# Attention's query-state products on the other half of the output rows, in turn with the U products

## The diff under test

Y1 and Y of half `e` now land on partition half `1 - e` of `pY`, and the final store takes the halves in the opposite order. The Y1 products are no longer ahead of U: two U products and two Y1 products are issued in turn, after the waits for the inverse (`s_p`) and for the masked key products (`s_q`) that U alone had. The second `turn` moves behind the Y products on TensorE, and its copy on ScalarE behind the copies of Y; `logits_out` moves behind the copies of U.

```diff
--- before.py
+++ after.py
@@ -386,13 +386,11 @@
                     turn(2 * c - 2)
                 if c + 4 < NC:
                     diagonal(c + 4)
-                if c:
-                    logits_out(2 * c - 2)
                 for p in range(2):
                     act.wait_ge(s_uf, 2 * c + p + 1)
                     nc.scalar.copy(U[:, :, p], pieces(pB[:, p, 0:DM])).then_inc(s_u, 1)
                 if c:
-                    turn(2 * c - 1)
+                    logits_out(2 * c - 2)
                 act.wait_ge(s_df, c + 1)
                 for p in range(2):
                     nc.scalar.copy(St[:, :, p], pieces(pS[:, p, 0:DM])).then_inc(s_se, 1)
@@ -403,6 +401,8 @@
                         act.wait_ge(s_st[h % 4], h // 4 * 32)
                     nc.scalar.copy(xs[:, h % 4].rearrange("p (two x) -> p two x", two=2),
                                    pY[:, :, a * 4 * D:a * 4 * D + 4 * D]).then_inc(s_y, 1)
+                if c:
+                    turn(2 * c - 1)
                 if c + 1 < NC:
                     z_out(c + 1)
                     first_block(c + 1)
@@ -611,26 +611,24 @@
                     turn(2 * c - 2)
 
                 pe.wait_ge(s_r, 2 * c + 2)
-                for u in order:
-                    for e in range(2):
-                        ins = nc.tensor.matmul(pY[half(e), parity(u), place(u)], kq[half(e), sk, u, C:2 * C],
-                                               own(St, half(e), u), start=(u in (0, 4)), stop=False,
-                                               skip_group_check=True)
+                pe.wait_ge(s_p, c + 1)
+                pe.wait_ge(s_q, min(2 * c + 10, 2 * NC))
+                with_q = [(u, e) for u in order for e in range(2)]
+                for p in range(2):
+                    solved = [(u, t) for u in order if parity(u) == p for t in range(2)]
+                    for i in range(0, NP, 2):
+                        for u, t in solved[i:i + 2]:
+                            ins = nc.tensor.matmul(pB[half(t), p, place(u)], P[half(t), c % PRING, u],
+                                                   own(R, half(t), u), start=True, stop=True)
+                        if i + 2 == NP:
+                            ins.then_inc(s_uf, 1)
+                        for u, e in with_q[p * NP + i:p * NP + i + 2]:
+                            ins = nc.tensor.matmul(pY[half(1 - e), parity(u), place(u)], kq[half(e), sk, u, C:2 * C],
+                                                   own(St, half(e), u), start=(u in (0, 4)), stop=False,
+                                                   skip_group_check=True)
                 ins.then_inc(s_y1, 1)
                 if c:
                     logit(2 * c - 2)
-
-                pe.wait_ge(s_p, c + 1)
-                pe.wait_ge(s_q, min(2 * c + 10, 2 * NC))
-                for p in range(2):
-                    for u in order:
-                        for t in range(2):
-                            if parity(u) == p:
-                                ins = nc.tensor.matmul(pB[half(t), p, place(u)], P[half(t), c % PRING, u],
-                                                       own(R, half(t), u), start=True, stop=True)
-                    ins.then_inc(s_uf, 1)
-                if c:
-                    turn(2 * c - 1)
 
                 pe.wait_ge(s_ks, c + 1)
                 pe.wait_ge(s_u, 2 * c + 2)
@@ -644,10 +642,12 @@
                 pe.wait_ge(s_y1, c + 1)
                 for u in order:
                     for e in range(2):
-                        ins = nc.tensor.matmul(pY[half(e), parity(u), place(u)], QA[tokens(u, e), sk, u, 1],
+                        ins = nc.tensor.matmul(pY[half(1 - e), parity(u), place(u)], QA[tokens(u, e), sk, u, 1],
                                                own(U, tokens(u, e), u), start=False, stop=(u in (11, 15)),
                                                skip_group_check=True)
                 ins.then_inc(s_yf, 1)
+                if c:
+                    turn(2 * c - 1)
                 if c + 5 < NC:
                     gram(2 * c + 10)
                 if c + 1 < NC:
@@ -1200,7 +1200,7 @@
                     sp.wait_ge(s_ob, t * 4 + j + 2)
                     for e in range(2):
                         rows = slice(e * HALF, e * HALF + HALF)
-                        sp.dma_start(out_d[(t * 4 + j) // 2, (t * 4 + j) % 2, e], ob[j][rows]).then_inc(s_st[j], 16)
+                        sp.dma_start(out_d[(t * 4 + j) // 2, (t * 4 + j) % 2, 1 - e], ob[j][rows]).then_inc(s_st[j], 16)
             for j in range(4):
                 sp.wait_ge(s_st[j], NG2 * 32 + 16)
```

## The program it belongs to

```python
def _attn_ref(q, k, v, beta):          # (4, 8, 768, 48), float32
    k_n = k / (norm(k) + 1e-6)
    for t in range(S):
        y[:, :, t] = einsum('bhd,bhde->bhe', q[:, :, t], state)
        v_old = einsum('bhde,bhd->bhe', state, k_n[:, :, t])
        state = state + beta_t * einsum('bhd,bhe->bhde', k_n[:, :, t], v_t - v_old)

x = attn_out as (3072 tokens, 384)
x = _moe_ref(x, w_skip, w_gate, w1, w2)     # each token: skip, or one of 8 experts
out = (silu(xn @ w_gate) * (xn @ w_val)) @ w_out    # xn = rms-normed x
```

## Where the time went without the edit

| what | us |
|---|---|
| median of 3 runs | 986.69 |
| lowest, highest | 981.12, 995.84 |
| span of the profiled execution | 992.0 |
| PE busy in it | 842.3 |
| DVE busy in it | 471.9 |
| ACT busy in it | 354.8 |
| Y1 products, L616, PE busy | 28.4 |

### One profiled run, no edit

The page is one execution under the profiler, slowest core; times in us unless marked ns, Lnnn a source line. Parts: engine busy times, 40 slices in busy tenths (PEclk is TensorE's granted clock), DMA queues, the critical chain, the costliest instruction groups (busy, mean ns, idle before and its releaser), DMA issues. The chain is left out here.

```text
span 992.0 us, 22731 instructions
## 1 busy us (share of the span) xinstructions
PE 842.3 (85%) x9706; PEld 751.8 (76%) x9706; DVE 471.9 (48%) x881; ACT 354.8 (36%) x619; POOL 129.8 (13%) x148
## 2 busy tenths in 40 slices
PE   3064989899983379999909999999999999999996
PEld 3053877778872279999908888888888888888886
DVE  5958885889205436666615443223223223223222
ACT  3032544554542145555524442232142142142111
POOL 3040330312100224253410000000000000000000
PEclk9567776986886679999968999999999999999999
DMA  8323343522214386656621002002002001001001
GB/s 296 154 73 116 120 152 110 178 77 74 83 35 160 149 323 223 237 192 232 228 83 32 1 1 64 1 1 64 1 0 64 0 0 32 0 0 32 1 1 32
DMA packets 28817, 89.80 MB, mean 91 GB/s; under 512 B 4128, under 2 KB 16544, under 8 KB 26048
## 3 DMA queue, kind: packets, MB, share of 16 engines
q1 hardware_dynamic: 26304, 81.13, 23.9%
q0 software_dynamic: 2432, 7.47, 2.4%
HBM read 71.29 MB, written 17.30 MB: 89 GB/s over the span
## 5 line engine op out<-in xcount | busy, mean ns | idle before, releaser
L1358 PE MATMUL pg<-xT,wg 128*128 128x512 f32 x648 | 165.0, 398 | 1.7 <-DVE xT L1290 1.7
L1342 PE MATMUL po<-wo,hh 128*128 128x384 f32 x864 | 163.7, 337 | 0.1
L1358 PE MATMUL pv<-xT,wv 128*128 128x512 f32 x648 | 159.4, 390 | 0.0
L1300 DVE TENSOR_TENSOR hf<-pv,sil 128x512 f32<-128x512 f32 x72 | 49.8, 691 | 227.8 <-PE pv L1358 200.9
L1342 PEld LDWEIGHTS po<-wo,hh 128*128 128x128 f32 x864 | 153.2, 188 | 5.6 <-DVE hh L1302 0.4
L1358 PEld LDWEIGHTS pv<-xT,wv 128*128 128x128 f32 x648 | 122.4, 189 | 26.3
L1358 PEld LDWEIGHTS pg<-xT,wg 128*128 128x128 f32 x648 | 121.1, 190 | 26.4 <-DVE xT L1290 3.0
L1249 ACT CAST hh<-hf 128x512 fp32r<-128x512 f32 x72 | 44.7, 621 | 152.5 <-DVE hf L1300 152.5
L1245 ACT ACTIVATE sil<-pg 128x512 f32<-128x512 f32 x72 | 43.2, 600 | 151.0 <-PE pg L1358 150.9
L1092 PE MATMUL ph<-xh,w1h 128*128 128x256 f32 x576 | 72.6, 288 | 2.1 <-DVE xh L1041 2.1
L1092 PEld LDWEIGHTS ph<-xh,w1h 128*128 128x128 f32 x576 | 72.2, 197 | 2.5 <-issue 2.5
(11 more groups left out here) (181 smaller groups left out, 1014.6 us busy)
## 6 DMA issues: line engine op xcount, KB each, us to landing
w1s<-in_w SPq DMA_DIRECT2D x9, 1536.0 KB, 6.9
w2s<-in_w SPq DMA_DIRECT2D x9, 1536.0 KB, 6.2
kq<-in_kq SPq DMA_DIRECT2D x24, 512.0 KB, 4.9
kn<-in_ktok SPq DMA_DIRECT2D x12, 384.0 KB, 4.2
vt<-in_vtok SPq DMA_DIRECT2D x12, 384.0 KB, 3.7
ktok<-in_ktok SPq DMA_DIRECT2D x12, 384.0 KB, 3.8
x_gather<-xs SPq DMA_DIRECT2D x24, 192.0 KB, 2.3
x_next<-xs SPq DMA_DIRECT2D x24, 192.0 KB, 2.8
```

Of the source, the lines that this page charges most:

```text
L1300: v.tensor_tensor(hf[:], pv[f % 2][:], sil[:], ALU.mult).then_inc(s_hf, 1)
L1342: ins = nc.tensor.matmul(po[j][:, 0:DM], a[:, j * 128:(j + 1) * 128], w[:, f, :], start=(f == 0 and n == 0), stop=(f == K2 - 1 and n == 2))
L1358: ins = nc.tensor.matmul(ps[:], a[:, k, c], x[:, k, :], start=(k == 0 and n == 0), stop=(k == KD - 1 and n == 2))
```

## Expected

TensorE, almost without a gap in attention's chunks, was taken as the bound. Per chunk 2.0 + 0.1 - 1.2, near 0.9 us, at low clock 1.5 to 2; over twelve chunks about 12 us, giving 975 us, range 964 to 986.

## Timing with the edit

Run time went up by 1.2%.

| | before | after |
|---|---|---|
| median, us | 984.97 (4 runs) | 997.68 (4 runs) |
| lowest, highest | 981.12, 995.84 | 990.33, 1000.07 |
| ratio of the times | | 1.0124, 95% interval 1.0078 to 1.0169 |
| span of the profiled execution | 992.0 | 998.3 |
| PE busy in it | 842.3 | 822.6 |

The kernel is 1.2% slower, within 2%, and outside the range that was forecast (964 to 986). TensorE is busy 19.7 us less in the profiled execution, and the kernel still ends later. Some executions of a kernel come out over 1.5% above its fastest one at a lower granted clock, and the ratios, as well as the times given for the last two experiments, leave these out.

What follows compares the result with a forecast made beforehand.

Steps and rivals of the forecast that it cites:

- Y1 and U on four quarters: In attention's chunks, Y1 and U issued in turn take about 2.1 us instead of 4.1, 2.0 us less per chunk.
- The new waits give back: Ahead of Y1, TensorE idles about 1.2 us in chunks that form key products, about 1.1 us in late ones.
- Beyond these gaps nothing in the loop costs more: Per chunk at full clock the net was 2.0 + 0.1 - 1.2, near 0.9 us, without a further loss term.
- VectorE may keep back part: In the early chunks VectorE is nearly full and may keep back part of the gain; no size given.
- Low clock makes the saving larger: In attention's chunks at low clock the net gain is some 1.5 to 2 us, against near 0.9 at full clock.
- The transposes that move cost nothing: In each chunk the transpose that moves back costs nothing more.
- the logit product covers the copy of U: The logit product covers U's copy, so the 0.20 us wait ahead of the state products goes.
- The way to the other side: New gaps of over 1 us per chunk lower the clock, late chunks lose several us each: about 1010 us; chance 0.04.

Runs made afterwards that it cites:

- the last two experiments: The kernel before with one wait moved ahead of Y1: for the masked key products, 1002.7 us, ratio 1.0182; for the inverse, 1001.82 us, ratio 1.0176.

## Afterwards

### Why the prediction was wrong

The main cause of the measured outcome is the two waits (for ScalarE's copy of the inverse and for VectorE's masking of the key products) that now stand ahead of Y1. In the kernel before Y1 (the products of the queries and the state) ran, 2.07 us a chunk, while they were pending. With only these waits moved and all else as before, the kernel took 1017.4 us against 988.3, 2.5% more (interval 1.6 to 3.5%). With half of Y1 put back ahead of them in the changed kernel the time was that of the kernel before, 988.6 us, ratio 0.9985. By themselves the waits cost 25 to 29 us in the timed runs, and the idle time that they opened directly ahead of Y1 was 13.7 us in the profiled one; the forecast counted only such idle time.

Point by point (U are the products with the inverse, and the phase is Y1 and U together):

- *Y1 and U on four quarters of TensorE's array take 2.1 us instead of 4.1 on two.* Right. 128 records took 2.09 us in a chunk at full clock, and over the loop the phase fell from 57.9 to 31.6 us, 26.3 us less where 24 were forecast at full clock. The Trainium skill, page "TensorEngine Tiling (Array Packing)", section "Key Properties", says that different tiles can load weights and multiply in parallel; the trace agrees, with 128 records on four quarters in the time that 64 took on two.
- *The new waits give back about 1.2 us a chunk in the chunks that form key products, 1.1 in the late ones, some 14 us in all.* The gaps directly ahead of the phase had that size: 30.9 us over the loop against 16.0 us, 14.8 us more. In part this was luck, since they did not come evenly. Most were 1.2 to 1.6 us, but in the third and fourth chunk TensorE waited 3.27 and 3.02 us, as VectorE came to the masking late, and the long wait of the second chunk shrank from 13.41 to 12.05 us.
- *Beyond these gaps nothing in the loop costs more.* This is the step that failed: the sum had no term for the rest of the loop, only the remark that VectorE may keep back part. In the profiled runs PE's other idle time rose by 7.2 us and its other work, the same instructions, took 10.1 us longer, so -26.3 + 14.8 + 7.2 + 10.1 = +5.8 us stands where the forecast had about -12. The run with only the two waits moved shows the same from the other side: the gaps ahead of Y1 grew by 13.7 us, and the kernel took 25 us (by the ratio) to 29 us (by the medians) longer. Its profiled loop grew by 19.0 us, 11.4 of them idle time and 7.6 the same instructions taking longer, with the mean clock of the loop at 0.79 instead of 0.82. Part of the waiting is an echo between the engines: in that run VectorE stood 5.34 us waiting for late key products of PE, then reached the next masking late, and PE waited 2.45 us for it. Over the loop VectorE waited 30.1 us for key products there against 18.3 us before.
- *Low clock makes the saving larger.* The saving in the phase yes; but all other work was priced as if its clock would stay. PE's other instructions in the loop took 142.1 us before and 152.2 us after, with the loop's clock at 0.82 and 0.77. With the changed order on the old two quarters they took 138.3 us at 0.83. So the four quarters save 24.8 us in the phase and bring only 12.7 us in the medians (1010.4 against 997.7), and about 6.5 us by the ratios to the kernel before (1.019 and 1.0124). The Trainium skill, page "TensorE: Matmul & The Clock Gate", section "What's actually happening", has it that "the default state is throttled, and activity releases the throttle"; the granted clock of these two sets of runs agrees in direction, 0.897 with the phase spread on two quarters and 0.888 with it packed on four, but the runs of the kernel before range from 0.889 to 0.906 by themselves, so this is no proof.
- *The transposes that move cost nothing, and the logit product covers the copy of U.* Held in the chunk that was read: PE went from Y1 and U to the logit product and to the state products with no gap in which it waited for ScalarE. Over the loop the waits for the copy of U fell from 2.2 to 0.6 us. What the moved transposes do to the time was not measured by itself.
- *The way to the other side, with 0.04 for slower by over 2%: the gaps lower the clock and the time is about 1010 us.* The clock of the profiled loop did fall, from 0.82 to 0.77, and the kernel became slower. But closing the gaps does not undo it: with five products that nobody reads put into each gap, the kernel took 1002.1 us with a mean clock of 0.892 (0.80 in the loop), no better than the changed kernel's 997.7 us at 0.888.

The two waits don't divide: the wait for the masking alone cost 1.8% (0.9 to 2.7), that for the inverse alone 1.8% (1.1 to 2.4). What remains open is why the loop's other work ran at a lower clock, and how the 25 to 29 us of the moved waits split in the timed runs between idle time and clock, since the split above comes from one profiled run of each kernel. How much the moved transposes give or take is open too.

### What to carry to other kernels

Before a phase is fused with a later one, list what the later one waits for, and which work lies over that wait now: here 2.07 us of Y1 a chunk hid two waits, and losing the cover cost 25 to 29 us by itself, about twice the 14 us of idle time that it opened directly ahead of Y1. Keep enough of the independent work in front of the wait to last until it ends; half of Y1 was enough to win the loss back. And where the granted clock moves between its two levels, price a change over the full loop, other work included: here 26.3 us saved in one phase came with 10.1 us more for the instructions around it.

### What the runs showed of the hardware

Sixty-four float32 64x48 products (128 records) took 2.09 us in turn on four quarters of the array, and half as many took 2.07 us on two quarters.

The same instructions outside the Y1 and U phase took 138.3 us at a mean granted clock of 0.83 with that phase on two quarters, and 152.2 us at 0.77 with it on four, in one profiled run each. The clock's two levels are 1.2 and 2.4 GHz, and more of the second loop was spent at the lower one. Whether the packing did that is not shown: with both waits early and two quarters the loop's clock was 0.79, and with half of Y1 ahead of the waits and four quarters it was 0.79 too. Filling 1.2 us gaps with full-array products moved the mean clock of the runs by only 0.004, and that of the profiled loop from 0.77 to 0.80.

The kernel before also varies from run to run, in the main along that clock: on one chip it took 984 to 986 us at 0.904 to 0.906 and 995 us at 0.889, though at 0.896 and 0.898 it took 996 and 985 us. A difference of 1% in this kernel therefore needs several runs on one chip.

Gaps of PE that the profile puts down to "issue" in the loop came to 14.4 us before and 29.2 us after, summed over the lines of PE's timeline. In the last four chunks those ahead of the phase are the wait for the inverse (5.7 us in all), as PE started 0.10 us behind the end of ScalarE's copy each time; the others, such as 3.12 us ahead of the L552 products at 200.20 us of the changed kernel, were not explained, and no run tested them.
